# Half a probability tile turned ahead of the scores of two tiles on, the other half behind them

### What is the reference?

```python
B, H, S, D = 2, 8, 768, 64
mask = q_bucket[:, :, :, None] == k_bucket[:, :, None, :]      # from 6 signs of q @ proj, k @ proj
scores = scale * np.matmul(q, k.transpose(0, 1, 3, 2))
scores = np.where(mask, scores, -1000000000.0)
scores = scores - np.max(scores, axis=-1, keepdims=True)
attn = np.exp(scores)
attn = attn / (np.sum(attn, axis=-1, keepdims=True) + 1e-09)
return np.matmul(attn, v).astype(np.float32)
...
x = np.ascontiguousarray(attn_out.transpose(0, 2, 1, 3)).reshape(B * S, H * D)
x = _moe_ref(x=x, **moe_kwargs)
return _moe2_ref(x=x, **moe2_kwargs)
```

### Which lines change?

`turn` now does one half of the tile, which it is given. In a step, the first half of tile n is turned first, then come the scores of tile n+2, then the second half of tile n. What is computed, and all that the other engines do, stays as it was.

```diff
-            def turn(n, i):
+            def turn(n, i, b):
 
                 pe.wait_ge(probs_ready, n + 1)
-                for b in range(2):
-                    if not isinstance(n, int) or n >= 1:
-                        pe.wait_ge(pt_lo, n * 2 + (b - 1))
-                    for c in range(HT):
-                        chunk = b * HT + c
-                        mm = pe.transpose(psT[b][:, c * P:(c + 1) * P],
-                                          probs[i % 2][:, chunk * P:(chunk + 1) * P], ident[:])
-                    mm.then_inc(pt_ready, 1)
+                if not isinstance(n, int) or n >= 1:
+                    pe.wait_ge(pt_lo, n * 2 + (b - 1))
+                for c in range(HT):
+                    chunk = b * HT + c
+                    mm = pe.transpose(psT[b][:, c * P:(c + 1) * P],
+                                      probs[i % 2][:, chunk * P:(chunk + 1) * P], ident[:])
+                mm.then_inc(pt_ready, 1)
...
                 for s in range(STEPS):
                     n, i = pr * STEPS + s, s % QT
+                    turn(n, i, 0)
                     if not (last and s >= STEPS - 2):
                         j2, i2 = (s + 2) // QT % 2, (s + 2) % QT
                         qk(n + 2, j2, i2, (pr + (s + 2) // STEPS + 1) * (COPIES * 16))
-                    turn(n, i)
+                    turn(n, i, 1)
```

### Where does the old version spend its time?

How to read it: one execution, slowest core, us unless ns; L and a number is a source line. 1 busy time by engine, 2 the same in 40 slices (tenths; PEclk the granted TensorE clock), 3 DMA queues, 4 the chain that set the end, 5 groups by cost and what they waited for, 6 DMA issues and landing times.

```text
span 1228.9 us, 19681 instructions
## 1 busy us (share of the span) xinstructions
PE 1176.3 (96%) x6250; PEld 1035.3 (84%) x6251; DVE 523.5 (43%) x1186; ACT 417.9 (34%) x854; POOL 603.7 (49%) x317
## 2 busy tenths in 40 slices
PE   5999999997999999999999999999899999999995
PEld 4888898886899999999999999888678888888874
DVE  5999999997222222222222222346611111111114
ACT  2888888886111111111111111213222222222232
POOL 4254545535373040312222223233979996995963
PEclk9999999999999999999999999999999999999998
DMA  4333333321891314141010010123434443333465
GB/s 124 77 85 80 92 88 82 73 59 69 311 356 60 148 35 171 35 174 35 34 34 34 34 35 1 69 78 117 157 112 145 145 167 123 145 145 111 145 186 199
DMA packets 51244, 134.30 MB, mean 109 GB/s; under 512 B 7936, under 2 KB 14080, under 8 KB 48128
## 3 DMA queue, kind: packets, MB, share of 16 engines
q1 hardware_dynamic: 35552, 84.68, 21.3%
q0 software_dynamic: 12048, 42.50, 9.9%
q10 hardware_dynamic: 3600, 6.56, 1.4%
HBM read 74.30 MB, written 45.64 MB: 98 GB/s over the span
## 4 chain that ended last, share of the span: by engine, by line
PE 70%; POOL 2%; DVE 1%; issue 1%; DMA 1%; ACT 0%; POOLq 0%; SPq 0%; DVEq 0%
PE m_psH L1165 22%; PE m_psY L1182 21%; PE sl_psH L1331 12%; PE sl_psY L1373 10%; PE sl_psT L1365 2%; PE sl_psX L1355 1%; PE sl_psY L1452 1%; POOL m_w1h L92 1%; PE rt_psQ L1218 0%; POOL sorted_x L1053 0%; POOL m_w1l L1105 0%; PE rt_psX L1206 0%; DMA sl_xrow<-sorted_x 0%; DMA sorted_x<-acc,rt_place 0%; DVE m_rest L1976 0%
## 5 line engine op out<-in xcount | busy, mean ns | idle before, releaser
L1472 ACT ACTIVATE m_hh<-m_psH 128x384 fp32r<-128x384 f32 x128 | 63.0, 492 | 442.8 <-PE m_psH L1165 442.8
L1165 PE MATMUL m_psH<-x,m_w1h 128*128 128x384 f32 x1024 | 200.8, 337 | 4.4 <-PEq L132 4.4
L1165 PEld LDWEIGHTS m_psH<-x,m_w1h 128*128 128x128 f32 x1024 | 180.9, 189 | 7.0 <-issue 4.7
L1633 DVE SCALAR_TENSOR_TENSOR m_hl<-m_psH,m_hh 128x384 fp32r<-128x384 f32 x128 | 71.3, 557 | 203.8 <-ACT m_hh L1472 203.8
L1644 DVE SCALAR_TENSOR_TENSOR acc<-m_psY,m_gates,acc 128x512 f32<-128x512 f32 x84 | 62.9, 750 | 146.6 <-PE m_psY L1182 145.6
L92 POOL TENSOR_TENSOR m_w1h<-m_w1raw,one 128x2048 fp32r<-128x2048 f32 x8 | 28.8, 3602 | 190.0 <-PE m_psH L1165 173.3
L1165 PE MATMUL m_psH<-x,m_w1l 128*128 128x384 f32 x512 | 110.0, 336 | 0.0
L1182 PE MATMUL m_psY<-m_w2h,m_hh 128*128 128x512 f32 x384 | 103.9, 392 | 0.0
L371 POOL TENSOR_TENSOR acc<-olow,rnorm 64x384 f32 (+1 forms) x32 | 32.2, 1007 | 144.9 <-DVE olow L678 144.9
L1182 PE MATMUL m_psY<-m_w2l,m_hh 128*128 128x512 f32 x384 | 103.3, 391 | 0.0
L1182 PE MATMUL m_psY<-m_w2h,m_hl 128*128 128x512 f32 x384 | 102.9, 390 | 0.0
(11 more groups left out here) (325 smaller groups left out, 2220.2 us busy)
## 6 DMA issues: line engine op xcount, KB each, us to landing
m_raw<-in_moe_w POOLq DMA_DIRECT2D x27, 1024.0 KB, 5.5
sorted_x<-zero SPq DMA_DIRECT2D x6, 4096.0 KB, 17.0
m_w1raw<-in_moe_w SPq DMA_DIRECT2D x8, 1024.0 KB, 5.0
m_w2raw<-in_moe_w SPq DMA_DIRECT2D x8, 1024.0 KB, 6.5
sl_xrow<-sorted_x SPq DMA_DIRECT2D x27, 256.0 KB, 2.7
sorted_y<-sl_y ACTq DMA_DIRECT2D x25, 256.0 KB, 2.1
k<-kN SPq DMA_DIRECT2D x32, 192.0 KB
m_raw<-in_moe_w SPq DMA_DIRECT2D x5, 1024.0 KB, 4.8
```

The lines of the kernel that those rows point to most:

```text
L1165: mm = pe.matmul(psH[fc % 2][:, 0:HALF], w[u][:, c, fc * P:(fc + 1) * P], x[:, b * KC + c, cols], start=n + c == 0, stop=n == 2 and c == K ...
L1472: act.activation(hh[g % 2][:, fc, :], psH[fc % 2][:, 0:HALF], ACT.Relu).then_inc(h_hi, 1)
L1633: dve.scalar_tensor_tensor(hl[g % 2][:, fc, :], psH[fc % 2][:, 0:HALF], 0.0, f(hh[g % 2][:, fc, :]), ALU.max, ALU.subtract).then_inc(h_lo, 1)
```

### How fast was the old version?

| | |
|---|---|
| time, median of 3 | 1228.38 us |
| profiled execution, its own time | 1230.53 us |
| its span in the profile | 1228.9 us |
| TensorE matmul busy over the span | 1176.3 us (96%) |
| VectorE busy | 523.5 us (43%) |
| ScalarE busy | 417.9 us (34%) |
| `low`, L662, mean of one | 548 ns x192 |
| `exp`, L554, mean of one | 994 ns x96 |
| `row_max`, L651, mean of one | 952 ns x96 |
| `high`, L546, mean of one | 494 ns x192 |

### Did it help?

The edit cost 4.4% of the run time.

| | before | after |
|---|---|---|
| time, median | 1228.31 us (1227.74 to 1229.1, 4 runs) | 1282.16 us (1281.71 to 1282.94, 4 runs) |
| ratio to before, 95% interval | | 1.0439 (1.042 to 1.0457) |
| span in the profile | 1228.9 us | 1280.0 us |
| TensorE busy, share of the span | 1176.3 us (96%) | 1182.9 us (92%) |

The account below looks back on a forecast made before the run. The prediction took a 3.18 us loop through low, half turning, scores and maximum to bound the attention step. Against 2.82, 96 steps gave 35 us, bits up to 11 more; taken as 40, hence 1268 us, range 1248 to 1285.

Parts of the forecast that it names:

- the circle: Attention step: low of tile n-1, half turned, scores and maximum of n+2, low of n; 3.18 us against 2.82.
- No engine's lead can shorten it: Attention: the 3.18 us loop from one low to the next holds however far ahead any engine runs.
- The other outcome: Attention: early releases, TensorE never stalls ahead of scores, most of ScalarE's 17.6 us wait saved; near 1215 us; faster 0.05.
- the sum: Attention: 0.36 us in each of 96 steps, 35 us, plus up to 11 us for bits; taken as 40 us.
- the half turning: TensorE in the attention: turning the tile's first half ahead of the scores adds 0.41 us to the loop.
- The release: Attention, between VectorE's first low and TensorE's half turning: about 0.1 us, an estimate.
- Part of it is lost in slack: Attention: of up to 11 us more from bits between maximum and low, part would not lengthen the kernel.
- the sixth step: Attention, one step in six: bits of 0.67 us between maximum and low, 16 times, up to 11 us more.

### Why was the prediction right, and where its sum was off?

The prediction was slower, 1268 us within 1248 to 1285; the kernel took 1282.16 us. Direction and mechanism held; one cost was missing, and two terms were off.

- **The main cause is the circle.** With half a tile's turning ahead of the scores, the scores wait for VectorE to have read the bank of the tile before (`low`), VectorE's row maximum waits for the scores, and the next read of that bank stands behind the maximum in VectorE's list. In the changed kernel this takes 3.08 us in a plain step, where a step had averaged 2.80. With the first read moved ahead of the maximum on VectorE, and the first copy ahead of the exponential on ScalarE, TensorE's new order cost only 0.49% (1236.56 us) instead of 4.39%.
- **The step time follows the circle's length.** With TensorE's order of before, and only a wait for the read put ahead of the scores, plain steps took 2.86 to 3.03 us and the kernel 1255.14 us. With half a turning between, it is 3.08 and 1282.16. With a whole turning between, behind both reads, it is 3.60 and 1318.02 (one run). The last length, 3.58, had been worked out before its run; for the wait alone 2.66 had been, which was too short.
- **"No engine's lead can shorten it" was right.** The other outcome, in which TensorE never stalls and ScalarE's 17.6 us wait for turned tiles is saved, did not come: that wait rose to 23.7 us in 60 to 280 us. TensorE stood 22.7 us ahead of turnings, waiting for the read, where it had stood 2.7.
- **The length was 3.18 us in the sum and 3.08 on the chip.** The difference is the half turning: I took half the duration of six transposes, 0.41 us, but the scores begin 0.30 us behind the first transpose. The release, put at 0.1 without a row, is 0.1: the turning begins 0.61 us behind the start of two reads that take 1.01 together.
- **"Part of it is lost in slack" was wrong for the sixth step.** There `bits`, a VectorE operation of 0.67 us for the mask, stands between maximum and read. It delays the circle by 0.58 to 0.66 us, nearly all of its length: without the addition of 1e-9, that step takes 3.66 us or, in other groups, 3.74, against 3.08. Between maximum and read the circle has no slack; behind the reads VectorE has some.
- **The missing term was a hold of VectorE by GpSimd.** A VectorE operation of 128x3 elements that adds 1e-9 to the row sums rose from 338 to 1313 ns, since the new rhythm put it behind the start of a GpSimd operation, and it ended as that one ended. Taking it out of the changed kernel saved 18.5 us (1263.63 us), out of the kernel before 9.5 us (1220.6). So the hold adds about 9 us to the change's cost, 8.5 of them between the first and the last exponential. The rest was paid before too, much of it in one addition behind the last exponential, which took 3.68 us before and 3.09 after.
- **The sum again.** In the changed kernel without the addition, a group of six steps takes four at about 3.08, one of 3.28, in which small work stands on TensorE ahead of the turning, and one of 3.66: 19.26 us, or 3.21 a step, and the trace gives 3.21 over all. The holds bring 3.35. Against 2.80 that is 0.54 us in each of 95 steps, 51.5 us of the 53.9.
- **The number was in part luck.** Without the addition in either kernel the change costs 43.0 us, near the 40 of the sum. There a half turning taken 0.11 us too long, 10 us in 95 steps, made up for terms that were too small. With the hold the time came within 3 us of the range's upper end, and nothing in the sum or the other outcome stood for a hold.

The Trainium skill, SBUF — State Buffer, section "Who interferes with whom", says that `tensor_scalar` can enter a mode that takes the port pair shared with GpSimd, and that the second to issue "fully blocks" until the first is done. The trace agrees: the addition, a `tensor_scalar`, was 1.70 us long and ended 0.03 us after a GpSimd operation, while a reciprocal in its place took 0.17 us beside one. In which mode the addition ran, no run shows.

### What carries over to other kernels?

When an instruction moves up in an in-order list, follow what it waits for around all engines: if the chain comes back to the same operation one step later, its length in measured durations is the least step time, however much lead the buffers give. If one engine's order is changed, let the others' lists follow it; here that brought the time back to within 0.5% of before. And a step that gets longer shifts when engines meet: look for small operations whose duration ends with another engine's.

### What did the runs show of the hardware?

- A VectorE `tensor_scalar` of 128x3 elements from SBUF to SBUF, 0.21 us at its shortest, was held up to 1.77 us in the steady steps of the changed kernel, and 3.68 us behind the last exponential of the kernel before, until the end of the GpSimd operation that ran. A `reciprocal` of the same shape in its place was never held (158 to 169 ns in 32, 27 of them wholly beside a GpSimd operation).
- Such a hold does not cost all that it takes. In the changed kernel two holds in six steps, 1.70 and 0.92 us long, lengthened their steps by 0.94 (4.60 against 3.66) and 0.15 us (3.23 against 3.08), as VectorE would otherwise have waited for scores.
- The `tensor_scalar` of 128x1 elements (L655) was not held: 153 to 156 ns in all 96, and 0.15 us at 134.08 us, beside a GpSimd operation that ran from 132.83 to 134.65.
- Three transposes of 128x128 ahead of a matmul put the matmul's start 0.30 us behind the first of them, in the plain steps of the changed kernel.
